# Expert stage of an attention and two-MoE kernel: when the staged weight piece is split, and where the routing visits stand among the matmuls

### What is the reference?

```python
def _moe2_ref(x, w_gate, w1, w2):          # x: 3072 x 384, E = 8, F = 1024
    cap = N // E
    flat = (x @ w_gate).flatten()
    for idx in np.argsort(-flat):          # best logit first
        tok, e = (int(idx) // E, int(idx) % E)
        if assigned[tok] >= 0 or counts[e] >= cap:
            continue
        assigned[tok] = e
        counts[e] += 1
    for e in range(E):
        mask = assigned == e
        out[mask] = np.maximum(x[mask] @ w1[e], 0.0) @ w2[e]
```

### What does the change do?

ScalarE splits the staged piece after hidden tile 3 and not 2 (in expert 6 after tile 4, and there the row splits after tile 3). VectorE splits it after `index` and not before `settle` in experts 0 to 5, and after tile 4 and 3 in experts 6 and 7. The places of `tie`, `own`, `slots` and of some row transposes and counts move, and the last two pieces that wait for the row gathers change order.

```diff
-        CHOICE = [(68, "tie", 1), (77, "own", 1), (98, "slots", 1)]
-        TURN = [(122, "count", 2, 0), (125, "digit", 2, 0), (127, "row", 1, 0), (131, "row", 1, 1),
-                (134, "count", 2, 1), (136, "row", 1, 2), (141, "digit", 2, 1)]
-        TURN_5 = [(110, "own", 2), (127, "row", 1, 0), (130, "slots", 2), (131, "row", 1, 1), (136, "row", 1, 2)]
-        ROWS_6 = [(44, "row", 1, 0), (48, "row", 1, 1), (53, "row", 1, 2)]
+        CHOICE = [(66, "tie", 1), (72, "own", 1), (90, "slots", 1)]
+        TURN = [(122, "count", 2, 0), (125, "digit", 2, 0), (127, "row", 1, 0), (130, "row", 1, 1),
+                (133, "row", 1, 2), (135, "count", 2, 1), (142, "digit", 2, 1)]
+        TURN_5 = [(112, "own", 2), (127, "row", 1, 0), (130, "slots", 2), (131, "row", 1, 1), (136, "row", 1, 2)]
+        ROWS_6 = [(50, "row", 1, 0), (55, "row", 1, 1), (60, "row", 1, 2)]
@@ sync: loads of the pieces
-                for n in (0, 1, 3, 2, 4):
+                for n in (0, 1, 3, 4, 2):
@@ scalar
                 for s in range(NF2):
                     hidden(k, s)
-                    if s == 2:
+                    if s == (3 if k != NE - 2 else 4):
                         split_piece(k)
-                    if k == NE - 2 and s == 2:
+                    if k == NE - 2 and s == 3:
                         for j in range(CB):
                             split_rows(k + 1, j)
@@ vector, experts 0 to 5
                 choose(r)
-                split_piece(k)
                 settle(r)
                 low_part(k, 4)
                 place(r)
                 low_part(k, 5)
                 index(r)
+                split_piece(k)
@@ vector, experts 6 and 7
                     low_part(k, s)
-                    if s == 2:
+                    if s == (3 if k == NE - 1 else 4):
                         split_piece(k)
-                    if k == NE - 2 and s == 2:
+                    if k == NE - 2 and s == 3:
                         for j in range(CB):
                             split_rows(NE - 1, j)
```

### What did one profiled run look like?

One profiled execution on the slowest core, in us unless ns is written; L12 is line 12 of the kernel. 1 busy time (PEld: TensorE's weight loads), 2 busy tenths in 40 slices (PEclk: granted clock), 3 DMA queues, 4 the chain that ended last, 5 costly groups with the idle time before them and its releaser, 6 DMA issues.

```text
span 870.8 us, 15642 instructions
## 1 busy us (share of the span) xinstructions
PE 838.8 (96%) x6129; PEld 726.0 (83%) x6129; DVE 507.2 (58%) x1136; ACT 264.9 (30%) x490; POOL 222.3 (26%) x193
## 2 busy tenths in 40 slices
PE   7999999999999999999999999979999999999795
PEld 6988888888888888888888888868888889989795
DVE  5577646666666665666665444556667657756220
ACT  1243324333333333334333444301122122122221
POOL 4533333333333333332321300001112111122111
PEclk7599999999999999999999999979999999999898
DMA  8445125566565556556564455417457466565830
GB/s 250 135 153 157 47 76 177 192 202 199 167 216 182 193 179 202 189 193 216 178 203 154 165 178 198 158 38 258 161 197 251 176 216 219 199 225 176 334 131 27
DMA packets 62905, 156.05 MB, mean 179 GB/s; under 512 B 8304, under 2 KB 11760, under 8 KB 62832
## 3 DMA queue, kind: packets, MB, share of 16 engines
q1 hardware_dynamic: 56304, 140.90, 47.7%
q0 software_dynamic: 3072, 9.44, 3.3%
q10 hardware_dynamic: 3456, 4.72, 1.5%
HBM read 103.65 MB, written 51.38 MB: 178 GB/s over the span
## 4 chain that ended last, share of the span: by engine, by line
PE 83%; DMA 8%; DVE 3%; issue 2%; SPq 2%; POOL 1%; ACT 1%; POOLq 0%; ACTq 0%; DVEq 0%
PE ACC L1352 24%; PE U L1339 23%; PE U L1480 8%; PE ACC L1493 8%; DMA stage<-in_ew 5%; PE P L1311 4%; PE P L1224 3%; PE P L1308 2%; PE P L1412 2%; DMA rk<-x_rows,rowidx 2%; PE P L1255 2%; PE P L1327 1%; PE P L1233 1%; SPq L548 1%; PE P L1240 1%
## 5 line engine op out<-in xcount | busy, mean ns | idle before, releaser
L886 DVE TENSOR_TENSOR hr<-hr 128x512 f32<-128x512 f32 x96 | 71.5, 744 | 115.1 <-ACT hr L683 114.7
L683 ACT ACTIVATE hr<-U 128x512 f32<-128x512 f32 x96 | 57.3, 597 | 224.8 <-PE U L1339 224.8
L1352 PE MATMUL ACC<-HH,WH 128*128 128x512 f32 x282 | 117.7, 417 | 0.0
L1339 PE MATMUL U<-XH,WH 128*128 128x512 f32 x288 | 114.4, 397 | 0.0
L1339 PE MATMUL U<-XL,WH 128*128 128x512 f32 x288 | 114.2, 397 | 0.0
L1339 PE MATMUL U<-XH,WL 128*128 128x512 f32 x288 | 114.1, 396 | 0.0
L1352 PE MATMUL ACC<-HH,WL 128*128 128x512 f32 x282 | 111.6, 396 | 0.0
L1352 PE MATMUL ACC<-HL,WH 128*128 128x512 f32 x282 | 111.5, 395 | 0.0
L589 POOL TENSOR_TENSOR tok<-tok,sdiag 128x384 f32<-128x384 f32 x24 | 29.9, 1247 | 242.7 <-DVE sdiag L867 242.7
L896 DVE TENSOR_TENSOR HL<-hr,HH 128x512 fp32r<-128x512 f32 x96 | 75.0, 781 | 21.8 <-ACT HH L667 21.6
L667 ACT ACTIVATE HH<-hr 128x512 fp32r<-128x512 f32 x96 | 60.7, 632 | 84.9 <-DVE hr L886 84.9
(11 more groups left out here) (199 smaller groups left out, 1560.4 us busy)
## 6 DMA issues: line engine op xcount, KB each, us to landing
stage<-in_ew SPq DMA_DIRECT2D x80, 256.0 KB, 3.1
split_high<-stage SPq DMA_DIRECT2D x80, 256.0 KB, 2.0
split_low<-stage SPq DMA_DIRECT2D x80, 256.0 KB, 2.0
WH<-split_high SPq DMA_DIRECT2D x40, 512.0 KB, 5.6
WL<-split_low SPq DMA_DIRECT2D x40, 512.0 KB, 6.2
tok<-in_tok SPq DMA_DIRECT2D x24, 576.0 KB, 6.0
rk<-in_rk SPq DMA_DIRECT2D x22, 448.0 KB, 5.2
stage<-in_dw SPq DMA_DIRECT2D x8, 768.0 KB, 4.3
```

Source lines behind the costliest of these rows:

```text
L683: nc.scalar.activation(hr[:, s % 2, :], U[s % 2][:, :], ACT.Relu).then_inc(relu_done, 1)
L886: tt(hr[:, s % 2, :], hr[:, s % 2, :], hr[:, s % 2, :], ALU.mult).then_inc(sq_done, 1)
L1339: ins = mm(U[s % 2][:, :], w_up((WH, WL)[a], k, s), (XH, XL)[b][:, q, k, :], start=(n == 0), stop=(n == 3 * KT - 1))
L1352: ins = mm(ACC[j][:, :], w_down((WH, WL)[a], s, j), (HH, HL)[b][:, s % HRING, :], start=(s == 0 and a == b), stop=(s == NF1 - 1 and a == 1))
```

### How long did it take before?

| | |
|---|---|
| median of 3 runs | 868.86 us (868.59 to 869.13) |
| profiled execution | 872.64 us, span 870.8 us |
| PE busy | 838.8 us (96%) |
| DVE, ACT, POOL busy | 507.2, 264.9, 222.3 us |
| mean granted TensorE clock | 0.965 |

### Faster or slower?

The edit saved 1.0% of the run time.

| | before | after |
|---|---|---|
| median of 4 runs | 869.00 us (868.59 to 869.69) | 860.93 us (858.15 to 861.33) |
| profiled execution | 872.64 us, span 870.8 us | 861.18 us, span 859.3 us |
| PE busy | 838.8 us (96%) | 837.2 us (97%) |
| mean granted TensorE clock | 0.965 | 0.973 |

The ratio is 0.9898, 95% interval 0.9885 to 0.9912. The two profiles differ by 11.5 us, the medians by 8.1 us: the profiled execution of before lies 3.6 us above its median, and its waits in experts 0 to 5 are larger than those in another trace of the same code there (see the first experiment).

A forecast was written before the change was run, and what follows sets the result against it. TensorE, busy nearly throughout the expert stage, was taken as the bound, so only its waits count: 5.3 + 3.8 + 2.5 - 3.1 = 8.5 us less than 868.9, or 860.4, put at 861 for small waits left over; range 857 to 865.5.

The forecast's parts named there:

- I expect all 6.3 us back: Expert 6: taking the staged piece after tile 4 wins back TensorE's 3.8 us stall and about 2.5 us of low clock.
- The gathers and the loads come earlier, which is worth nothing by itself: Index, gathers and loads come about a microsecond earlier; TensorE waits for neither gathers nor loads, so counted as no gain.
- 5.3 us in seven waits: Experts 0 to 5: delayed tile 3, last-digit histogram and row splits cost TensorE 5.3 us, which the change should remove.
- A new wait of about 0.5 us in each of six experts, 3.1 us: Earlier tie, own and slots visits: VectorE's chain takes 5.3 us against 4.75 us of TensorE work, costing 3.1 us.

The follow-up runs named there:

- the first experiment: Kernel before with only expert 6 in the new order (tile 3 and rows first, piece after tile 4; rows at 50, 55, 60): 862.54 us against 869.48.

### Why was the prediction right?

It said 861 us and 860.93 was measured. That the agreement is this close is luck: the terms are off by up to 2.4 us and offset each other.

**The main cause of the measured 8.1 us is the end of one stall in expert 6.** In the kernel before, ScalarE waited 9 us for the staged weight piece with hidden tile 3 behind it in its queue. TensorE stood 3.8 us and ran the next matmuls at the lower clock. The first 18 took 5.7 us, and 3.4 us after a like wait at full clock in another kernel, so the clock cost 2.3 us. In four kernels around the change the two cures were given singly and together:

| | late visits (slots at 98) | early visits (slots at 90) |
|---|---|---|
| expert 6: piece before tile 3 | 868.0 us, stall 3.5 us | 861.3 us, stall 0.2 us |
| expert 6: piece after tile 4 | 861.6 us, none | 860.9 us, none |

Either is enough, and only with neither is the time back within 1.2 us of the kernel before (869.2 beside that run). The step "I expect all 6.3 us back" was right: expert 6's new order by itself, on the kernel before, gave 6.9 us. In its trace the stretch from the sixth tie matmul to the last matmul is 68.8 us, against 75.2 before. The whole change has 68.1 us there, with two more expert matmuls (0.35 us) in the stretch. The forecast had left out a wait of 0.8 us for the row gathers in expert 6. With expert 6's order alone it is still 0.7 us, with ScalarE's split alone moved 0.2 us, and after the whole change the view names none; what shortened it is not shown.

**"The gathers and the loads come earlier, which is worth nothing by itself": wrong.** With the early visits and everything else but expert 6's order, the kernel was already 8.1 us faster (861.34 us). The piece landed 8.0 us after expert 6's first tile and not 12.8. Of these 4.8 us, 2.3 are an earlier start of its load, and two things in the traces make it up. First, `index` comes earlier against the tiles: 13.0 us ahead of expert 6's first tile and not 11.9 (804.49 - 792.61 before, 800.41 - 787.42 with the early visits). Second, from `index` to the issue of the load it is 10.6 us rather than 11.8. In the kernel before the third gather overlaps VectorE's large comparison and takes 2.47 us; where VectorE's split stands behind `index`, the comparison comes later and the gather takes 1.00 us. This second part is not enough by itself: with the late visits and expert 6's old order it was there too (10.6 us), but `index` came 11.6 us ahead, and the stall was back. The other 2.4 us are the load itself, which took 10.4 us and not 12.8; why is not shown, and two executions of the same code differed by 2.9 us in expert 2 (12.8 and 9.9 us). The prediction had TensorE stand for this very load in expert 6, and yet counted an earlier load as worth nothing; it overlooked that a load on no critical path feeds an in-order queue which is on one. As the new order of expert 6 removes the stall too, the error cost nothing in the sum.

**"5.3 us in seven waits" in experts 0 to 5: 2.4 us too large.** It was a true row of an untypical execution. A second trace of the same code there had 2.9 us, without the two long waits. Moving ScalarE's split alone, which removes the two long waits, gained nothing measurable (869.17 against 869.48 us).

**"A new wait of about 0.5 us in each of six experts, 3.1 us": nearly right, but it left out what the old places would cost in the new order.** The distance from tie to slots shows 0.45 us in an expert (5.06 us, against 5.67 before with six more matmuls of 0.175 us between them), 2.7 us in six. VectorE's chain was 0.3 us shorter than forecast, mostly because `settle` no longer stood behind the split, and TensorE's own work 0.13 us shorter. With the old places the first count of the next expert waits instead, 2.5 us in five experts, and the kernel is no faster (861.57 us).

The balance of experts 0 to 5 was forecast at 5.3 - 3.1 = 2.2 us. Against the kernel with expert 6's new order alone, whose code in these experts is that of before, the whole change took 180.4 us and not 182.2 from the first expert matmul to the sixth tie. As that tie now stands two matmuls (0.35 us) earlier, the gain is 1.4 us. The waits that the view names account for 2.9 us less five times 0.45, or 0.65; the other 0.75 us lie in gaps that it does not name. With the measured terms the sum is 2.9 + 0.75 + 0.8 + 3.8 + 2.3 - 2.7 = 7.9 us, an estimate from different traces, against 8.1 measured. The forecast's 8.5 came near it because 1.6 us of small waits left out stood against the 2.4 us too much.

**What was not settled:** whether the new order of the last two loads has a part in the early landing. With expert 6's old order and the early visits, but the loads in the old order, one trace showed the piece 1.7 us later and a wait of 1.9 us; the times (863.4 us, 858.4 to 866.0) overlap with those of the new load order (861.0 to 863.1).

### What carries over to other kernels?

When an in-order engine has to take a late transfer and also feeds the matmuls, put the transfer's consumer behind the last tile that the matmuls need before it; here that order alone was worth 6.9 us on the kernel before, and nothing measurable (861.3 against 860.9 us) once the load came early enough. Two changes that remove the same stall do not add: try them singly and together, or the value of each is unreadable. Before a wait is put into a sum, look at a second execution of the same code, and subtract from a measured chain whatever waiting the change itself will take out of it.

### What did the runs show of the hardware that was not expected?

**A wait of about the same length lowered the clock in one execution and not in another.** The kernel before stood 3.8 us; TensorE's windows then show (us, busy, instructions, granted clock, DMA share, GB/s):

```profile
817.00:822.00 5.00, 1.17 (x6) 0.76 1.03 414
822.00:827.00 5.00, 5.00 (x19) 0.55 0.49 161
827.00:832.00 5.00, 5.00 (x30) 1.00 0.97 337
```

0.55 is near the 1.2 GHz level, 1.00 is 2.4 GHz. With the old order of expert 6 and the late visits TensorE stood 3.5 us and went on at full clock:

```profile
808.00:813.00 5.00, 1.49 (x9) 1.00 1.02 379
813.00:818.00 5.00, 5.00 (x30) 1.00 1.02 414
```

The first nine matmuls took 1.84 us there, and 3.25 us in the kernel before. After a wait of 5.2 us (ScalarE's split alone moved) they took 3.25 us as well, and after one of 1.9 us (old order of the loads) 1.84 us. The Trainium skill, page "TensorE: Matmul & The Clock Gate", section "What's actually happening", says that idleness brings the array from 2.4 to 1.2 GHz, and that the window it looks at runs free of the kernel. The kernel before agrees with the first. By the second it may be a matter of where the wait falls; no run here tells that from its being 0.3 us shorter.

**A gather issued by GpSimd took 2.47 us beside one VectorE comparison.** In expert 5 of the kernel before the two overlap. The timeline of GpSimd, and after it that of VectorE (start, us, what):

```profile
794.94 1.01 POOL L636 DMA_INDIRECT rk<-x_rows,rowidx  x1 [0.31 <-issue]
796.26 2.47 POOL L636 DMA_INDIRECT rk<-x_rows,rowidx  x1 [0.30 <-issue]
```

```profile
796.10 1.75 DVE L1046 TENSOR_TENSOR tok<-tok 128x3072 bf16<-128x3072 bf16 x1
```

The same gather took 2.47 us in all three kernels in which the comparison had started about 0.15 us before it (before, expert 6 alone, ScalarE's split alone). It took 1.00 us in the other five: in three the comparison started after the gather had ended, and in two (those with the late visits) the two overlapped, but the gather had started 0.19 us before the comparison, which took its usual 1.75 us. The rows of the whole change with the late visits put back show it, GpSimd first:

```profile
794.58 1.00 POOL L636 DMA_INDIRECT rk<-x_rows,rowidx  x1 [0.30 <-issue]
```

```profile
794.77 1.75 DVE L1046 TENSOR_TENSOR tok<-tok 128x3072 bf16<-128x3072 bf16 x1
```

So it is not the overlap alone that costs the 1.5 us; the gather came second wherever it was slow. The Trainium skill, page "SBUF — State Buffer", section "Who interferes with whom", says that a `tensor_tensor` with both inputs in SBUF contends with GpSimd's reads, and that the order of issue decides which of the two blocks. The three slow gathers agree: each starts second and ends after the comparison. The same section reports a probe in which `tensor_tensor` did not stall a DMA; the indirect DMA here was held up, by these rows.

**A 512 KB load issued behind six others took 10.4 to 13.9 us**, by the chains of waits of the kernels with expert 6's old order. The DMA engines were 0.9 to 1.0 busy meanwhile. In expert 2 the same load took 12.8 us in the profile of before (share 0.79) and 9.9 us in the kernel with only expert 6 changed (share 0.96), whose code is the same there.
